# Rows as a stream of 128-row blocks, layer four turned round, routing in 18 groups, and the next route's first comparison at the opening of each pass

### Which function is being tuned?

```python
# q, k, v: (4, 8, 576, 64).  x after attention: (2304, 512)
x = attention_pooled_by_4(q, k, v) + attention_local(q, k, v)   # |i - j| < 4
# mixture of experts: E = 8, 1024 hidden, capacity 2304 // 8 = 288
logits = x @ w_gate                                  # (2304, 8)
for idx in argsort(-logits.flatten()):               # greedy over all (token, expert) pairs
    if token not assigned and count[expert] < 288: assign
for e in range(8):                                   # exactly 288 rows each
    out[mask_e] = relu(x[mask_e] @ w1[e]) @ w2[e]    # layers one and two
# dense part, 2048 hidden, for all rows
h = x @ w_in                                         # layer three
out = (max(h, 0) + alpha * min(h, 0)) @ w_out        # layer four
```

### What does the change do?

1. **Blocks of 128 rows.** The rows of all experts form one stream. Layers one and two still take 288 rows a pass. Layers three and four take whole blocks of 128 of what is there: 256, 256, 256 and 384 rows in passes 0 to 3, and again in 4 to 7. What is left over (32, 64, 96, 0 rows; `LEFT`) waits in `xy` and is copied to its front at the end of the pass (`act_left`, `dve_left`).
2. **Layer four turned round.** The stationary operand is now the hidden tile of 128 rows, the moving one is `wout`'s 512 columns, and the output is rows by features. A step has 3 matmuls of 512 columns a block, 6 or 9 in all, in place of 12 of 288. The turning back, its copies and buffers go: the sums go from PSUM to `rows` by ACT (blocks 0 and 2) and DVE (block 1), and from there to `out`. `rows` also takes the gathered rows.
3. **Routing in 18 groups of 128** in place of 24 of 96. For this the gate's logits lie in 128 partitions: a quarter of the tiles (1 or 2 of each batch's 6) are cut into three pieces of 32 tokens, with four matmuls a piece, into partitions 96 to 127; two copies a batch in place of one.
4. **Order.** `dve_route(e, k + 1, 0)` stands ahead of `dve_first` of step 0, no longer behind it.

```diff
-            for c in range(DC):
-                last = nc.tensor.matmul(pG[0:T, x * E:(x + 1) * E], xT[:, x % 3, c, :], wg[:, c, :], ...
+        if x < CUT[b]:
+            for i in range(T // 32):
+                at = (x * (T // 32) + i) * E
+                for c in range(DC):
+                    last = nc.tensor.matmul(pG[T:T + 32, at:at + E], xT[:, x % 3, c, 32 * i:32 * i + 32], wg[:, c, :],
...
-    JT = CAP // T
+    LEFT, CHUNK = [0], []
+    for _ in range(E):
+        CHUNK.append((LEFT[-1] + CAP) // SLOTS * SLOTS)
+        LEFT.append(LEFT[-1] + CAP - CHUNK[-1])
+    BLOCKS = [n // SLOTS for n in CHUNK]
...
     def pe_fourth(e, k, j):
-        for c in range(DC):
-            last = three(pY[c][:, 0:CAP], wout[:, 0, j, c * 128:(c + 1) * 128], wout[:, 1, j, c * 128:(c + 1) * 128],
-                         hid[:, r, 0, :], hid[:, r, 1, :], j == 0, j == FC2 - 1)
+        for i in range(BLOCKS[k]):
+            tokens = slice(i * SLOTS, (i + 1) * SLOTS)
+            last = three(pY[i], hid[:, r, 0, tokens], hid[:, r, 1, tokens], wout[:, 0, j, :], wout[:, 1, j, :],
+                         j == 0, j == FC2 - 1)
...
-    def pe_turn_back(e, k, j):
...
+    def dve_left(e, k):
+        e.wait_ge(h_in_psum, k * NC)
+        e.wait_ge(y_lo, k * DC)
+        at = CHUNK[k - 1]
+        v.tensor_copy(xy[:, 1, :, 0:LEFT[k]], xy[:, 1, :, at:at + LEFT[k]].bitcast(F32)).then_inc(left_lo, 1)
...
-    def dve_output(e, k):
-        for c in range(1, DC, 2):
-            e.wait_ge(o_in_psum, k * DC + c + 1 + ONE)
-            if c == 1:
-                e.wait_ge(o_turned, k * JT + ONE)
-            v.tensor_copy(oT[:, c, :], pY[c][:, 0:CAP]).then_inc(oT_dve, 1)
+    def dve_output(e, k, more):
+        for i in range(1, BLOCKS[k], 2):
+            e.wait_ge(o_in_psum, blocks_to(k) + i + 1 + ONE)
+            if i == 1:
+                e.wait_ge(rows_stored, k + ONE)
+                if more:
+                    e.wait_ge(x_turned, (k + 1) * JT + JT)
+            v.tensor_copy(rows[:, i, :], pY[i]).then_inc(o_dve, 1)
...
+        if more:
+            dve_route(e, k + 1, 0)
         for s in range(FIRST):
             if s < FC:
                 dve_first(e, k, s)
...
-    T, J = 96, 1 << max(DIGIT_BITS)
+    TILE, SLOTS, T, J = 96, 128, 128, 1 << max(DIGIT_BITS)
```

More of the change, by code:

```diff
@@ L157, in attention @@
     pO = psum[:, 512 * 7:512 * 7 + HP * T]
-    pG = psum[:, 512 * 7 + HP * T:512 * 7 + HP * T + NT * E]
+    CUT = [b % 2 + 1 for b in range(B)]
+    WHOLE_AT = [sum(NT - CUT[a] for a in range(b)) for b in range(B)]
+    CUT_AT = [sum(CUT[:b]) * (T // 32) for b in range(B)]
+    pG = psum[:, 512 * 7 + HP * T:512 * 7 + HP * T + max(max(CUT) * (T // 32), NT - min(CUT)) * E]
     qk_in = [sem("qk_in0"), sem("qk_in1")]
@@ L375, in pe_gate @@
             e.wait_ge(wg_in, 16)
-        for c in range(DC):
-            last = nc.tensor.matmul(pG[0:T, x * E:(x + 1) * E], xT[:, x % 3, c, :], wg[:, c, :],
-                                    start=(c == 0), stop=(c == DC - 1))
+        if x < CUT[b]:
[3 more added lines that the diff above has]
+                    last = nc.tensor.matmul(pG[T:T + 32, at:at + E], xT[:, x % 3, c, 32 * i:32 * i + 32], wg[:, c, :],
+                                            start=(c == 0), stop=(c == DC - 1))
+        else:
+            at = (x - CUT[b]) * E
+            for c in range(DC):
+                last = nc.tensor.matmul(pG[0:T, at:at + E], xT[:, x % 3, c, :], wg[:, c, :],
+                                        start=(c == 0), stop=(c == DC - 1))
         last.then_inc(gated, 1)
@@ L637, in make_route_consts @@
-    g.memset(f["ones"][:], 1.0).then_inc(made, 1)
-    g.memset(f["ones_row"][:], 1.0).then_inc(made, 1)
-    g.memset(f["before"][:], 1.0).then_inc(made, 1)
-    e.wait_ge(made, 9)
+    n, tiles, at, cut_at = 7, NT * T // TILE // B, 0, 0
+    for t in ("ones", "ones_row", "before"):
+        g.memset(f[t][:], 1.0).then_inc(made, 1)
+    e.wait_ge(made, n)
+    for b in range(B):
+        cut, n = b % 2 + 1, n + 1
+        g.iota(f["token_id"][0:TILE, at:at + tiles - cut, 0], pattern=[[1, tiles - cut]], base=b * tiles + cut,
+               channel_multiplier=0, allow_small_or_imprecise_dtypes=True).then_inc(made, 1)
+        e.wait_ge(made, n)
+        n += 1
+        g.iota(f["token_id"][TILE:T, cut_at:cut_at + 3 * cut, 0], pattern=[[1, cut], [0, 3]], base=b * tiles,
+               channel_multiplier=0, allow_small_or_imprecise_dtypes=True).then_inc(made, 1)
+        e.wait_ge(made, n)
+        at, cut_at = at + tiles - cut, cut_at + 3 * cut
@@ L741, in experts @@
     w2s = sb("w2s", [128, 2, 2, DM], F32R)
[L742 to L751 removed]
+    xy = sb("xy", [128, 2, DC, WIDE], F32R)
+    hid = sb("hid", [128, 3, 2, WIDE], F32R)
+    neg = sb("neg", [128, WIDE], F32)
+    act = sb("act", [128, 2, WIDE], F32)
+    rows = sb("rows", [SLOTS, JT, DM], F32)
     (open_l, best, pick, pick_n, choice, free, flip, key, digits_i, digits, place, enough, any_v, reach,
@@ L793, in experts, with blocks_to, by_act_to, by_dve_to @@
     USED_LEAD = NC - FC
+    def blocks_to(k):
+        return sum(BLOCKS[:k])
+    def by_act_to(k):
+        return sum((n + 1) // 2 for n in BLOCKS[:k])
+    def by_dve_to(k):
+        return sum(n // 2 for n in BLOCKS[:k])
+    def lefts_to(k):
+        return sum(LEFT[i] > 0 for i in range(k + 1))
+    def stores_to(k, j):
+        return 16 * sum(n > j for n in BLOCKS[:k])
+    def slots_of(k, j):
+        return LEFT[k] if j == 0 else 0, min(SLOTS, LEFT[k] + CAP - SLOTS * j)
     DELAY = 2
@@ L985, in pe_fourth, with pe_pass @@
             last.then_inc(h_used, 1)
-    def pe_turn_back(e, k, j):
-        if j == 0:
-            e.wait_ge(oT_act, (k + 1) * DC // 2 + ONE)
-            e.wait_ge(oT_dve, (k + 1) * DC // 2 + ONE)
-        else:
-            e.wait_ge(o_out, k * JT + j)
-        for c in range(DC):
-            last = nc.tensor.transpose(pX[0][0:T, c * 128:(c + 1) * 128], oT[:, c, j * T:(j + 1) * T], ident[:])
-        last.then_inc(o_turned, 1)
-    def pe_pass(e, k, more, back):
+    def pe_pass(e, k, more):
         for s in range(FIRST):
@@ L1008, in pe_pass @@
                 pe_route(e, k + 1, pe_piece[2 * s + 1])
-            if back and BACK <= s < BACK + JT:
-                pe_turn_back(e, k - 1, s - BACK)
         for s in range(SECOND):
@@ L1313, in vector @@
         e.wait_ge(alpha_in, 16)
-        dve_pass(e, 0, True)
-        for k in range(1, E - 1):
-            dve_pass(e, k, True)
-        dve_pass(e, E - 1, False)
+        for k in range(E):
+            dve_pass(e, k, k < E - 1)
     def unit_dst(n_local, resident, part):
@@ L1387, in act_pass @@
         if more:
+            if LEFT[k + 1] > 0:
+                act_left(e, k + 1)
             for j in range(JT):
                 act_x(e, k + 1, j)
-        for c in range(0, DC, 2):
-            e.wait_ge(o_in_psum, k * DC + c + 1 + ONE)
-            if c == 0:
-                e.wait_ge(o_turned, k * JT + ONE)
-            nc.scalar.copy(oT[:, c, :], pY[c][:, 0:CAP]).then_inc(oT_act, 1)
+        for i in range(0, BLOCKS[k], 2):
+            e.wait_ge(o_in_psum, blocks_to(k) + i + 1 + ONE)
+            if i == 0:
+                e.wait_ge(rows_stored, k + ONE)
+                if more:
+                    e.wait_ge(x_turned, (k + 1) * JT + JT)
+            nc.scalar.copy(rows[:, i, :], pY[i]).then_inc(o_act, 1)
     def scalar(e):
         over(e)
-        e.sem_inc(oT_act, ONE)
         for k, n in FIRST_UNITS[:SOON + AHEAD]:
```

239 lines of the change are left out of this document (126 added, 113 removed).

### What did one profiled run look like?

One profiled execution on the slowest core, in us unless ns is written; L12 is line 12 of the kernel. 1 busy time (PEld: TensorE's weight loads), 2 busy tenths in 40 slices (PEclk: granted clock), 3 DMA queues, 4 the chain that ended last, 5 costly groups with the idle time before them and its releaser, 6 DMA issues.

```text
span 999.7 us, 21390 instructions
## 1 busy us (share of the span) xinstructions
PE 907.8 (91%) x8236; PEld 849.8 (85%) x8236; DVE 637.2 (64%) x1674; ACT 339.9 (34%) x1065; POOL 319.7 (32%) x306
## 2 busy tenths in 40 slices
PE   6898999832699999999999999999999999999995
PEld 6687878731599988998999899889989998999995
DVE  4465857568588956765776577567657665772342
ACT  2647777730334142124213311421242133115211
POOL 4453645400440154027104501540262046015301
PEclk9769999975699999999999999999999999999998
DMA  7756551052352320212112121202121121202000
GB/s 161 161 128 155 124 140 49 18 159 81 101 177 62 98 81 25 86 46 73 49 57 76 53 85 32 78 25 85 46 72 49 55 77 55 86 27 83 25 1 24
DMA packets 122542, 76.64 MB, mean 77 GB/s; under 512 B 64328, under 2 KB 105288, under 8 KB 122440
## 3 DMA queue, kind: packets, MB, share of 16 engines
q1 hardware_dynamic: 119368, 65.83, 24.1%
q0 software_dynamic: 3072, 9.44, 3.2%
HBM read 65.81 MB, written 9.44 MB: 75 GB/s over the span
## 4 chain that ended last, share of the span: by engine, by line
PE 71%; DVE 14%; ACT 4%; SPq 3%; DMA 3%; issue 2%; POOL 2%; DVEq 0%; ACTq 0%; POOLq 0%
PE banks L872 18%; PE banks L874 17%; PE banks L873 16%; DVE onehot L1117 6%; SPq L198 3%; PE banks L890 3%; DVE place L1114 2%; PE banks L267 2%; ACT prob L513 2%; PE banks L881 2%; PE banks L356 2%; POOL w1s L1414 1%; DVE place L1115 1%; PE banks L304 1%; PE banks L255 1%
## 5 line engine op out<-in xcount | busy, mean ns | idle before, releaser
L1381 ACT CAST hid<-act 128x288 fp32r<-128x288 f32 x128 | 55.5, 433 | 338.9 <-DVE act L1214 338.9
L872 PE MATMUL banks<-hid,wout 128*128 128x288 f32 x512 | 155.1, 303 | 0.0
L874 PE MATMUL banks<-hid,wout 128*128 128x288 f32 x512 | 152.7, 298 | 0.0
L873 PE MATMUL banks<-hid,wout 128*128 128x288 f32 x512 | 151.2, 295 | 0.0
L872 PE MATMUL banks<-xy,win 128*128 128x288 f32 x480 | 143.6, 299 | 0.0
L873 PE MATMUL banks<-xy,win 128*128 128x288 f32 x480 | 141.9, 296 | 0.0
L874 PE MATMUL banks<-xy,win 128*128 128x288 f32 x480 | 141.3, 294 | 0.0
L1422 POOL DMA_INDIRECT turning<-x_rows,id_new x24 | 22.6, 941 | 351.4 <-DVE id_new L1188 346.6
L1414 POOL TENSOR_TENSOR w1s<-raw,w1s 128x512 fp32r<-128x512 f32 x62 | 85.7, 1382 | 130.2 <-ACT w1s L1349 130.2
L1212 DVE TENSOR_SCALAR neg<-banks,alph 128x288 f32<-128x288 f32 x128 | 66.2, 517 | 95.8 <-PE banks L874 84.1
L873 PEld LDWEIGHTS banks<-hid,wout 128*128 128x128 f32 x512 | 96.7, 189 | 0.0
(11 more groups left out here) (196 smaller groups left out, 2063.4 us busy)
## 6 DMA issues: line engine op xcount, KB each, us to landing
raw<-in_moe_w SPq DMA_DIRECT2D x128, 256.0 KB, 3.1
qn<-in_q SPq DMA_DIRECT2D x48, 96.0 KB, 2.3
kn<-in_k SPq DMA_DIRECT2D x48, 96.0 KB, 2.4
vn<-in_v SPq DMA_DIRECT2D x4, 1152.0 KB
x_rows<-xs SPq DMA_DIRECT2D x24, 192.0 KB, 2.2
raw<-in_moe_w_in SPq DMA_DIRECT2D x16, 256.0 KB, 3.6
raw<-in_moe_w_out SPq DMA_DIRECT2D x16, 256.0 KB, 4.1
vw<-in_v SPq DMA_DIRECT2D x16, 204.0 KB
```

The lines of the kernel that those rows point to most:

```text
L872: nc.tensor.matmul(out_ap, a_hi, b_hi, start=start, stop=False)
L873: nc.tensor.matmul(out_ap, a_lo, b_hi, start=False, stop=False)
L874: return nc.tensor.matmul(out_ap, a_hi, b_lo, start=False, stop=stop)
L1381: nc.scalar.copy(hid[:, (FC + j) % 3, 0, :], act[:, j % 2, :]).then_inc(h_hi, 1)
```

### How long did it take before?

| | |
|---|---|
| median of 3 runs | 1010.21 us |
| profiled execution: time | 1001.38 us |
| profiled execution: span | 999.7 us |
| PE, DVE, ACT, POOL busy | 907.8, 637.2, 339.9, 319.7 us |
| attention | 0 to 208 us |
| route of pass 0, gather, first turn | 208 to 261.5 us |
| passes 0 to 7 | 261.5, 356.1, 447.7, 539.5, 631.3, 723.0, 814.8, 906.6 us to 986.9 us |
| turn back and store of the last pass | 987 to 999.7 us |

### What was predicted before the run?

The PE bounds it: a dense matmul stream in SECOND, the same with waits in FIRST, where DVE and POOL lock each other out. Terms sum to -32.4 from 1001.4, giving 969, raised to 973 us for the median; range 950 to 996.

### What happened to the run time?

The edit saved 3.6% of the run time.

The changed kernel takes 968.24 us (median of 4 runs, 962.11 to 974.42) against 1012.89 us of the kernel before on the same chip (4 runs): ratio 0.9635, interval 0.9573 to 0.9696, faster. A second series gave 975.93 us (6 runs) against 1007.96 (11 runs): 0.9609, interval 0.9527 to 0.9692. The forecast was 973 us.

What follows compares the result with a forecast made beforehand.

Steps and rivals of the forecast that it cites:

- Turning back and routing: Turning groups leave the PE: -5.4 us. Routing in seven passes, with question 0 earlier and smaller comparisons and counts: -15.4 us.
- part (a): Opening of a pass: with question 0 ahead of step 0, POOL's instruction runs alone, -0.62 us.
- part (b): Comparison before the 1.20 us wait: starts earlier, gets at most 0.2 us shorter, half eaten by the lock: -0.1 us.
- part (d): Later comparisons and layer two's hand-over: a quarter fewer elements takes 0.2 to 0.4 us off each, -0.75 us.
- Layers three and four: Layer four's 864 matmuls of 512 columns at 227.5 ns replace 1536 of 134 ns: -9.5 us; layer three costs the same, 0.
- rival C: Layer four: long matmuls cost 263 ns like those of 408 columns, +31 us, 1004 us for the median; chance 10%.
- rival D: Layer four: a matmul of 512 columns takes 131 ns, 83 us less, 890 us; chance 1%.
- Stalls in SECOND: Layers three and four: DVE's work fits the PE time, but not in each step, +1.5 us (0 to 6).
- Route of pass 0: Routing ahead of pass 0 stands alone, so every saving in comparisons and counts shows: -3 us.
- The end: After the last matmuls: block 2 is copied, then issued, in place of copy, three turns and three copies: -3.6 us.
- Attention: Six tiles with 12 small gate matmuls in place of 4, and four more DVE copies: +2 us (0 to 7).
- Rival A: Layers one and two: the locking between DVE and POOL stays and savings are waited out, +12, 985 us; chance 13%.

Runs made afterwards that it cites:

- b1_q0_ahead: The kernel before with question 0 alone put ahead of `dve_first` of step 0: 1020.34 us in one run, 91.07 us a pass for 91.77.
- b2_turn_quarter: The kernel before with one transpose of four in each turning group, three quarters of the output's columns left out: 1003.03 us.
- x9_six_more: The changed kernel with six more matmuls in each count, whose result nobody reads: 977.47 us, 82.63 us a pass.
- a_again: Another execution of the changed kernel, nothing altered; its attention ended at 225.35 us, for 208.66 in the first.
- x2_pool_small: The changed kernel with POOL making the low part of only 8 of 512 columns from pass 1 on: 976.50 us, 79.9 us a pass of 256 rows.
- x10_two_late: The changed kernel with questions 2 and 9 one group more each and question 13 one fewer: 953.03 us, 0.9487 of the kernel before.
- x7_end_by_act: The changed kernel with ACT copying all three blocks of the last pass and DVE none: 979.59 us.
- x1: The changed kernel with question 0 put back behind `dve_first` of step 0: 962.67 us, 82.21 us a pass for 81.80.
- x4: The changed kernel without the stream, each pass taking its own 288 rows in blocks of 128, 128 and 32: 1040.94 us, 1.029 of the kernel before.
- x5: The changed kernel with the last question's 18 matmuls of 128 weight columns each split in 96 and 32: 978.16 us, 82.88 us a pass.
- x3: The changed kernel with question 2 one group later: 0.9662 of the kernel before, 82.02 us a pass for 81.8.
- b3: The kernel before with question 2 one group later: 1009.89 us, 91.89 us a pass for 91.77.

### Why was the prediction right, and where it was off?

The mechanisms were right, and the size in good part: -39.3 for -32.4 between the profiled executions, 968 for 973 in the median. The 7 us between the two sums are misses on both sides that partly cancel. Step by step:

- The passes can be cut at layer three's first matmul. FIRST of all eight takes 257.3 us for 279.7 before, **-22.4**; SECOND, to the end of layer four, 435.1 for 445.6, **-10.5**.
- **Turning back and routing, -5.4 and -15.4: right, mechanism by mechanism.** In FIRST -22.4 stand against -19.8, since one of the five counts, 7 x 0.15 us, lies in SECOND. Some 1.4 of the -22.4 are luck, as the row below this list shows.
- In passes 1 to 6 FIRST falls by 2.9 us. The second count comes 0.80 earlier: 0.63 by part (a), as b1_q0_ahead shows alone (0.62 forecast), and 0.17 by part (b) (0.1 forecast). The wait before it grows by 0.28 us all the same, as it must when the first turning group, which was waited out, is gone; b2_turn_quarter shows that alone, +0.33. The two other groups give 0.77 by their PE starts (0.72 forecast), four counts 0.63 by x9_six_more (0.60). The remaining 0.7 stand against the 0.75 of part (d), for which no run was made: 0.41 of them are waits before the fourth and fifth counts, 0.36 and 0.49 us from start to start before and 0.22 now.
- **Missed: the last question, -4.1.** It lies in SECOND. Its matmuls take 1.06 us a pass before and 0.47 now, seven times. I counted matmuls and not the width of their weights. This is the largest error of the sum.
- **Layers three and four, -9.5: -6.9.** That is left of the -10.5 with the last question (-4.1), the sixth count (-1.2) and the turns (+1.8) taken out. By the PE's starts layer four goes from 209.0 to 203.1 us and layer three from 215.7 to 214.7. Taking the 14 ns of the row of the same type was nearly right: 512 columns start every 232 ns, 19 over their columns; 864 times the 4.5 ns more than forecast are 3.9 us, and layer three, forecast at 0, gives 1.0 back. The 408-column row in bf16 would have misled upwards (rival C, 263 ns), and the 131 ns of rival D are nowhere in this trace. The narrow step was forecast at 2.82 us and takes 2.82.
- **Stalls in SECOND, +1.5: next to none.** PE busy 48.68 of 48.68 and 70.19 of 70.19. The slack of 1.3 us that I gave layer four's low part was enough.
- **Turns, +1: +1.8.** 128 columns start every 109 ns, not 88; the turns of a pass take 1.07 to 1.18 us where they took 0.88 in pass 0.
- **Route of pass 0, -3: -4.5.** Its PE works at clock 0.50, as in the earlier trace rows, so the forecast had that in it. A 64-digit comparison takes 0.40 us less and its count 0.34 less; from one such comparison to the next are 3.92 us for 4.68. Up to the start of the second of them (232.33 us, 232.70 before) 1.6 us are won, behind it 2.9, in the rest of the route, the gather and the first turn. That part, for which I had put down little, was not taken apart.
- **The end, -3.6: -3.1.** From the start of the last matmul to the end of the last issue are 3.99 us for 6.53, -2.5, where 2.6 and -3.6 were forecast; another 0.5 come off behind the last issue. The three stores pace this end: the first starts 0.80 us behind its block's copy, which I had not counted though it was there before too, and the third 2.57 behind the first, for which I had 1 us at most.
- **Attention, +2: open.** The +1.2 of the two executions is far less than the 30 us by which the attention of one kernel varies. The 144 records of the small gate matmuls start every 32 ns, 4.6 us, in place of 48 of the full tiles at 85 ns, 4.1: on the PE the price is about 0.5 us.

The luck lies in pass 0. Behind the second count the clock fell to 0.50 in the kernel before, and in this execution of the changed kernel it did not:

```profile
275.40:278.80 3.40, 3.40 (x35) 3.34 (x36) 2.67 (x4) 0.00 (x0) 1.00 (x1) 0.50 0.21 30
```

In a_again it fell there too, and pass 0 took 87.56 us for 86.09.

Rival A (the locking stays) was partly right, and that is the lesson of the case: question 0 left the lock, question 2 stayed in it, 1.77 us long for 1.97. It cost nothing against the forecast, which had left this wait nearly as it was, but the passes without it take 79.9 us (x2_pool_small) or 80.2 (x10_two_late) for 81.8.

### What carries over to other kernels?

Price a matmul of a new shape by the nearest row of the same type in the same dense stream, not by the nearest number of columns; here that was 4.5 ns off, the other 31. With 512 moving columns a stationary operand of 32 columns cost as much as a full one (235 for 231 ns), so collect rows until tiles are full before turning an operand round. When work ahead of a wait is taken away, expect the wait to grow, and compare where the instruction behind it starts, not how long it waited. When a wait is ended by an engine that was locked out, look at what both engines do in that stretch: moving one question forwards or back hands the wait to the next one in line, and only when all the late questions were moved (two edits here) did the time fall.

### What did the runs show of the hardware?

- The clock fell to 0.50 for 3.4 us behind some of the long waits in the passes, and the pass then took 1.0 to 1.6 us more. Of passes 1 to 6, with waits of 1.75 to 1.83 us from start to start in each: none in the changed kernel's first profile, one in its second, none in x7_end_by_act, one each in x1, x4 and x5, two in x9, four in b2_turn_quarter. One each in x3 (waits of 1.70) and in b3, where it began in the last 0.2 us of a wait of 2.00. None in the kernel before and b1 (1.49), and none in x2 and x10, whose waits are gone. What decides in which pass it falls stays open.
- DVE on 18 numbers a partition took 1.21 us beside POOL and 0.18 alone; also an instruction with one tensor operand and one number a partition (L1153) took 0.78 for 0.24. The Trainium skill (SBUF — State Buffer, on the shared port pair) has the lock held for the whole instruction; the trace agrees, both end within 0.03 us of POOL's instruction.
- An indirect store begins 0.80 to 0.82 us behind the copy of its block, in the three kernels looked at (ACT made the copy each time).
